# Queries and keys loaded as dims by tokens, and row maxima taken over two PSUM banks at once

**Profiler page.** The page is one execution under the profiler, slowest core; times in us unless marked ns, Lnnn a source line. Parts: engine busy times, 40 slices in busy tenths (PEclk is TensorE's granted clock), DMA queues, the critical chain, the costliest instruction groups (busy, mean ns, idle before and its releaser), DMA issues.

```text
span 639.5 us, 10827 instructions
## 1 busy us (share of the span) xinstructions
PE 625.6 (98%) x3313; PEld 552.5 (86%) x3313; DVE 409.8 (64%) x741; ACT 393.0 (61%) x604; POOL 368.2 (58%) x260
## 2 busy tenths in 40 slices
PE   8899999999999999999999999999999999999996
PEld 6689999999999989888888888888878888889885
DVE  6686868686777777443335777326777447877682
ACT  3567777777777779454445665446656463767761
POOL 3576989898989864375555444554445814332321
PEclk9999999999999999999999999999999989999999
DMA  7885768695969743344454545363534647999710
GB/s 173 149 183 144 174 165 200 145 232 128 229 138 201 165 129 79 91 135 128 115 153 143 165 131 164 131 221 124 156 120 138 227 182 241 405 397 400 277 48 26
DMA packets 98076, 111.18 MB, mean 174 GB/s; under 512 B 36849, under 2 KB 63819, under 8 KB 98044
## 3 DMA queue, kind: packets, MB, share of 16 engines
q1 hardware_dynamic: 95522, 106.12, 58.4%
q0 software_dynamic: 1600, 3.10, 1.3%
q10 hardware_dynamic: 922, 1.57, 1.2%
HBM read 76.58 MB, written 13.45 MB: 141 GB/s over the span
## 4 chain that ended last, share of the span: by engine, by line
PE 57%; issue 20%; POOL 12%; DMA 4%; DVE 3%; SPq 2%; ACT 1%; POOLq 1%; ACTq 0%; DVEq 0%
PE value_ps L757 14%; POOL wo_lo L1797 7%; PE bank L1005 6%; PE work_ps L708 5%; PE bank L831 5%; PE score_ps L732 5%; PE score_ps L739 5%; POOL wi_lo L1793 4%; PE bank L1045 3%; DMA raw_k<-in_k 3%; PE bank L1016 3%; PE work_ps L693 2%; PE bank L991 1%; SPq L399 1%; PE bank L842 1%
## 5 line engine op out<-in xcount | busy, mean ns | idle before, releaser
L1764 POOL TENSOR_TENSOR probs_lo<-probs,probs_hi 128x772 fp32r<-128x772 f32 x84 | 159.6, 1903 | 34.3 <-ACT probs L1122 34.3
L1797 POOL TENSOR_TENSOR wo_lo<-raw_rows,wo_hi 128x512 fp32r<-128x512 f32 x48 | 62.2, 1295 | 82.8 <-ACT wo_hi L1190 82.7
L1120 ACT ACTIVATE probs_hi<-score_ps 128x768 fp32r<-128x768 f32 x96 | 78.4, 817 | 50.4 <-PE score_ps L739 49.9
L1388 DVE TENSOR_REDUCE half_max<-work_ps 128x1 f32<-128x384 f32 x180 | 96.2, 553 | 20.1 <-PE work_ps L708 15.2
L1491 DVE TENSOR_TENSOR gf<-bank,sig 128x512 f32<-128x512 f32 x48 | 33.2, 691 | 96.7 <-ACT sig L1204 96.7
L1793 POOL TENSOR_TENSOR wi_lo<-raw_rows,wi_hi 128x512 fp32r<-128x512 f32 x48 | 70.2, 1462 | 40.7 <-ACT wi_hi L1143 38.7
L1204 ACT ACTIVATE sig<-bank 128x512 f32<-128x512 f32 x48 | 28.7, 598 | 99.6 <-PE bank L831 99.6
L1122 ACT ACTIVATE probs<-score_ps 128x768 f32<-128x768 f32 x96 | 77.8, 811 | 0.0
L757 PE MATMUL value_ps<-probs_hi,v_hi 128*128 128x386 f32 x192 | 66.6, 347 | 1.2 <-DVE un L1419 0.8
L757 PE MATMUL value_ps<-probs_lo,v_hi 128*128 128x386 f32 x192 | 66.3, 345 | 0.0
L708 PE MATMUL work_ps<-k_mask,q_mask 76*128 76x384 f32 x184 | 64.2, 352 | 1.7 <-DVE half_max L1388 1.1
(11 more groups left out here) (242 smaller groups left out, 1386.2 us busy)
## 6 DMA issues: line engine op xcount, KB each, us to landing
w_raw<-in_moe_w SPq DMA_DIRECT2D x8, 2048.0 KB, 13.0
raw_rows<-in_moe_w_in SPq DMA_DIRECT2D x48, 256.0 KB, 2.7
raw_rows<-in_moe_w_out SPq DMA_DIRECT2D x48, 256.0 KB, 2.7
w_raw<-in_moe_w SPq DMA_DIRECT2D x16, 512.0 KB, 3.6
w_more<-in_moe_w SPq DMA_DIRECT2D x4, 2048.0 KB, 13.4
q_hh<-hi_rows SPq DMA_DIRECT2D x30, 192.0 KB, 3.5
expert_rows<-pad_rows SPq DMA_DIRECT2D x19, 257.0 KB, 4.9
raw_q<-in_q SPq DMA_DIRECT2D x16, 192.0 KB, 3.4
```

What stands on the lines that cost most here:

```text
L1120: act.activation(probs_hi[s % RING][:, :, 0:HALF], score_ps[s % 2][:, :, 0:HALF], ACT.Exp, scale=float(D) ** -0.5)
L1388: dve.tensor_reduce(half_max[a][:, x, h:h + 1], ps, AX.X, ALU.max).then_inc(work_free, 1)
L1764: pool.tensor_tensor(probs_lo[s % RING][:], probs[s % 2][:], probs_hi[s % RING][:].bitcast(F32), ALU.subtract).then_inc(probs_ready, 1)
L1797: pool.tensor_tensor(wo_lo[:, s, :], raw_out[:, s, :], wo_hi[:, s, :].bitcast(F32), ALU.subtract).then_inc(wo_ready, 1)
```

**Starting point.**

- time, median of 3 runs: 641.69 us (640.4 to 643.17)
- the profiled execution, its own time: 641.3 us
- its span in the trace: 639.5 us
- TensorE busy (matmul): 625.6 us, 98%
- VectorE, ScalarE, GpSimd busy: 409.8, 393.0, 368.2 us
- 0 to 20 us: TensorE, VectorE, ScalarE, GpSimd busy: 16.73, 13.82, 6.73, 6.70 us
- 20 to 40 us: the same: 18.10, 13.81, 12.07, 11.87 us
- 160 to 190 us: the same: 30.00, 22.33, 23.29, 26.94 us
- 220 to 250 us: the same: 28.84, 22.54, 25.67, 17.96 us
- granted TensorE clock, 0 to 520 us: 1.00 of full speed

**Computes.**

```python
# attention: B, H, S, D = 2, 8, 768, 64; proj is 64 x 6
q_bits = (einsum('bhsd,dk->bhsk', q, proj) > 0)          # likewise k_bits
q_bucket = sum(q_bits * 2 ** arange(6))                  # likewise k_bucket
scores = q @ k.T / sqrt(D); scores = where(q_bucket == k_bucket, scores, -1e9)
attn = exp(scores - max(scores)); attn = attn / (sum(attn) + 1e-9)
x = (attn @ v), heads side by side: 1536 x 512
# dense layer
h = x @ w_in; x = (h * sigmoid(h)) @ w_out               # 512 -> 2048 -> 512
# layer of 8 experts, for tokens with x @ w_skip > 0; e is the best expert by x @ w_gate
out = x + softmax_weight[e] * (relu(x @ w1[e]) @ w2[e])  # 512 -> 1024 -> 512, other tokens: out = x
```

**Change tried.** The host hands over q and k as dims by tokens (two heads on the 128 partitions), so the T items go; ScalarE makes the high part from the loaded tile, GpSimd the low part. For the first pair, J is one matmul of the unsplit tiles. An M tile fills both banks of `work_ps`, and one VectorE instruction takes the maximum of both; its two matmuls stand side by side, usually seven places from the next two. Four of the twelve `probs_lo` of a pair are made by VectorE, from a full exponential that ScalarE writes over the scores in PSUM; the scores two steps later wait for it. Loads, spreads and constants are issued in another order.

```diff
+STEP_ITEMS = [[], [], [], _J[0:2], _J[2:4], _M[0:4], _M[4:6], _M[6:10], _M[10:12],
+              _MT[0:1] + _M[12:14], _M[14:18], _M[18:20]]
+LEFT_ITEMS = [_M[20:22], _M[22:24] + _MT[1:2]]
...
-PLACES = [(5, 5), (4, 4), (2, 4), (0, 2), (0, 3, 9), (3, 4, 8), (1, 4, 7), (0, 3, 4),
-          (0, 3, 8, 9), (2, 4, 7), (0, 4, 7), (0, 2, 6)]
+PLACES = [(), (), (), (2, 6), (2, 6), (1, 1, 8, 8), (5, 5), (2, 2, 9, 9), (6, 6),
+          (3, 7, 7), (3, 3, 9, 9), (6, 6)]
+LEFT_PLACES = [(3, 3), (0, 0, 8)]
+HIGH_AT = (2, 3), (0, 2)
+LOW_AT = (2, 3), (1, 2)
+LOW_ON_DVE = (4, 5, 8, 9), (1, 2, 3, 4), (1, 3, 5, 7, 8, 9, 10, 11)
...
-                for raw, rows, signal in ((raw_q, q_t, s[0]), (raw_k, k_t, s[1])):
-                    for a in (0, 1):
-                        sp.dma_start(raw[:, :, a, :], rows[:, bass.ds(head + a, 1), :].rearrange("p o (j d) -> p (o j) d", d=D)).then_inc(signal, 16)
+                for raw, rows, signal in ((raw_q, q, s[0]), (raw_k, k, s[1])):
+                    sp.dma_start(raw[:], rows[bass.ds(head * D, P), :]).then_inc(signal, 16)
...
-                    for j in range(3):
-                        rows = raw[:, 3 * h + j].rearrange("p a d -> p (a d)")
-                        last = pe.transpose(bank[:, j * P:(j + 1) * P], rows, ident)
+                    last = pe.matmul(bank[:, 0:HALF], proj_f[:, "qk".index(x), :], raw[:, cols], start=True, stop=True)
                 elif kind == "J":
...
                 pe.wait_ge(exp_done, STEPS * p + s + 1)
+                if s >= 2 and s - 2 in LOW_ON_DVE[kind]:
+                    wait_low(pe, p, s - 2, kind)
...
-                act.copy(hi_rows[:, "qk".index(x), h * HALF:(h + 1) * HALF],
-                         work_banks(p, idx)[0][:, 0:HALF]).then_inc(hi_ready, 1)
+                    act.copy(hi_rows[:, "qk".index(x), cols], raw[:, cols]).then_inc(hi_ready, 1)
...
-                act.wait_ge(probs_ready, STEPS * p + s + 1)
-                act.activation(probs[s % 2][:, :, 0:HALF], score_ps[s % 2][:, :, 0:HALF], ACT.Exp,
+                on_dve, turn = low_turn(p, s, kind)
+                if on_dve:
+                    full = score_ps[s % 2]
+                else:
+                    act.wait_ge(probs_pool, turn + 1)
+                    full = probs[LOW_ON_POOL[kind].index(s) % 2]
+                act.activation(full[:, :, 0:HALF], score_ps[s % 2][:, :, 0:HALF], ACT.Exp,
...
-                    dve.tensor_reduce(half_max[a][:, x, h:h + 1], ps, AX.X, ALU.max).then_inc(work_free, 1)
+                    dve.tensor_reduce(row_max[a][:, x:x + 1], work_ps[:, :, 0:HALF], AX.XY, ALU.max).then_inc(work_free, 2)
...
+                dve.tensor_tensor(probs_lo[s % RING][:, :, 0:HALF], score_ps[s % 2][:, :, 0:HALF],
+                                  probs_hi[s % RING][:, :, 0:HALF].bitcast(F32), ALU.subtract).then_inc(probs_dve, 1)
...
+                    pool.tensor_tensor(lo_rows[:, j, cols], raw[:, cols], hi_rows[:, j, cols].bitcast(F32),
+                                       ALU.subtract).then_inc(lo_ready, 1)
```

More of the change, by code:

```diff
@@ L70 @@
 C_N = C_SLOT + P
-_T = [("T", 0, x, h) for x in "qk" for h in (0, 1)]
+_X = [(x, h) for x in "qk" for h in (0, 1)]
 _J = [("J", 0, x, h) for x in "qk" for h in (0, 1)]
@@ L86 @@
 TODO = [range(int(a), int(b)) for a, b in zip(_ENDS[:-1], _ENDS[1:])]
-FIRST_ITEMS = _T + [_J[0], _J[2], _J[3], _J[1]] + _M[:2 * KT] + _MT[0:1] + _M[2 * KT:] + _MT[1:2]
+LEFT = int(_ENDS[-1])
+LEFT_TODO = [range(LEFT, LEFT + len(LEFT_ITEMS[0])), range(LEFT + len(LEFT_ITEMS[0]), NI)]
+FIRST_ITEMS = _J + _M[:2 * KT] + _MT[0:1] + _M[2 * KT:] + _MT[1:2]
 AHEAD = FIRST_ITEMS.index(_MT[0]) + 1
@@ L93 @@
 _FIRST = [(0, i) for i in range(AHEAD, NI)]
[L94 to L97, removed]
+_OWN_CUTS = [0, 4, 6, 10, 13]
+_SECOND = [(1, i) for i in range(LEFT)]
+_CUTS = [0, 2, 4, 8, 12, 16, 19, 23, LEFT]
+FIRST_TODO = ([_FIRST[a:b] for a, b in zip(_OWN_CUTS[:-1], _OWN_CUTS[1:])]
+              + [_SECOND[a:b] for a, b in zip(_CUTS[:-1], _CUTS[1:])])
 def item_of(p, idx):
@@ L105, in at, with low_turn @@
     return (FIRST_AT if isinstance(p, int) and p == 0 else AT)[item]
-PLACES = [(5, 5), (4, 4), (2, 4), (0, 2), (0, 3, 9), (3, 4, 8), (1, 4, 7), (0, 3, 4),
-          (0, 3, 8, 9), (2, 4, 7), (0, 4, 7), (0, 2, 6)]
-LEFT_PLACE = 3
-NTI = len(_T)
-VALUES_AT = 6
+PLACES = [(), (), (), (2, 6), (2, 6), (1, 1, 8, 8), (5, 5), (2, 2, 9, 9), (6, 6),
+          (3, 7, 7), (3, 3, 9, 9), (6, 6)]
+LEFT_PLACES = [(3, 3), (0, 0, 8)]
+NX = len(_X)
+FIRST, STEADY, LAST = range(3)
+HIGH_AT = (2, 3), (0, 2)
+LOW_AT = (2, 3), (1, 2)
+VALUES_AT = 6, 3
+LOW_ON_DVE = (4, 5, 8, 9), (1, 2, 3, 4), (1, 3, 5, 7, 8, 9, 10, 11)
+LOW_ON_POOL = tuple(tuple(s for s in range(STEPS) if s not in mine) for mine in LOW_ON_DVE)
+def low_turn(p, s, kind):
+    on_dve = s in LOW_ON_DVE[kind]
+    of = LOW_ON_DVE if on_dve else LOW_ON_POOL
+    return on_dve, len(of[STEADY]) * p + of[kind].index(s)
 LAG = 2
@@ L372, in features_to, with parts_to @@
             part_to(queue, k_mask[u][a], 0, hi_rows, 1, a, feature_in[a])
[L374 to L379, removed]
+        def parts_to(queue, u, a, which=range(5)):
+            parts = ((q_hh, 0, hi_rows, 0), (q_hh, 1, hi_rows, 0), (k_hl, 0, hi_rows, 1),
+                     (q_lm, 0, lo_rows, 0), (k_hl, 1, lo_rows, 1))
+            for i in which:
+                dst, below, rows, j = parts[i]
+                part_to(queue, dst[u][a], below, rows, j, a, score_in[a])
         def query_masks_to(queue, u, first=False):
@@ L458, in attention_loads @@
                     load_next_v(p, u, next_hp)
+                spread_feature(p + 1, 1 - u, 0, "q")
                 lay_shift(p, u, 1)
-                spread_features(p + 1, 1 - u)
+                spread_feature(p + 1, 1 - u, 1, "q")
+                for a in (0, 1):
+                    spread_feature(p + 1, 1 - u, a, "k")
                 if not first:
                     gather_sums(p - 1)
+                spread_parts(p + 1, 1 - u, 0)
+                if not first:
+                    store_inverse(p - 1)
                 spread_query_masks(p + 1, 1 - u)
                 spread_key_masks(p + 1, 1 - u)
-                if not first:
-                    store_inverse(p - 1)
-                spread_parts(p + 1, 1 - u, 0)
                 if not first:
@@ L719, in prep, with scores @@
                 last.then_inc(work_full, 1)
-            def scores(p, u, s):
+            def scores(p, u, s, kind):
                 a, j = divmod(s, KT)
@@ L743, in scores, with values @@
                     yield
-            def values(p, u, s, first=False):
+            def values(p, u, s, kind):
                 a, j = divmod(s, KT)
@@ L748, in values @@
                     pe.wait_ge(v_ready, 2 * p + 2)
-                pe.wait_ge(probs_ready, STEPS * p + s + 3)
+                wait_low(pe, p, s, kind)
                 hi, lo = probs_hi[s % RING], probs_lo[s % RING]
                 for h in (0, 1):
-                    if j == 0 and not (first and a == 0):
+                    if j == 0 and not (kind == FIRST and a == 0):
                         pe.wait_ge(sums_read, 4 * p + 2 * a - 1 + h)
@@ L761, in values, with pair @@
                         yield
-            def pair(p, u, first=False, with_prep=True):
+            def pair(p, u, kind=STEADY):
+                first, with_prep = kind == FIRST, kind != LAST
                 for s in range(STEPS):
@@ L783, in pair @@
                     prepare(0)
-                    for _ in scores(p, u, s):
+                    for _ in scores(p, u, s, kind):
                         place += 1
@@ L787, in pair @@
                     if s >= LAG:
-                        products = values(p, u, s - LAG, first)
+                        products = values(p, u, s - LAG, kind)
                     elif not first:
-                        products = values(p - 1, 1 - u, STEPS - LAG + s)
+                        products = values(p - 1, 1 - u, STEPS - LAG + s, STEADY)
                     else:
@@ L818, in _ @@
             pe.wait_ge(zeros_ready, NZERO)
-            pair(0, 0, first=True)
+            pe.wait_ge(proj_ready, 1)
+            pair(0, 0, kind=FIRST)
             with pe.Fori(0, PAIRS // 2 - 1) as it:
@@ L822, in _ @@
                 pair(2 * it + 2, 0)
-            pair(PAIRS - 1, 1, with_prep=False)
+            pair(PAIRS - 1, 1, kind=LAST)
             def hidden(n, c, s):
@@ L904, in _ @@
             for s in (STEPS - 2, STEPS - 1):
-                for _ in values(PAIRS - 1, 1, s):
+                for _ in values(PAIRS - 1, 1, s, LAST):
                     pass
@@ L1098, in _, with split_high @@
         def _(act):
-            def split_high(p, idx):
-                _, _, x, h = item_of(p, idx)
-                if idx == 0 and not (isinstance(p, int) and p == 0):
+            def split_high(p, x):
+                if x == "q" and not (isinstance(p, int) and p == 0):
+                    act.wait_ge(qk_in, 32 * p)
                     for a in (0, 1):
```

(90 more changed lines are left out.)

117 lines of the change are left out of this document (56 added, 61 removed).

**Estimate beforehand.** The prediction took in-order TensorE to set the pace in the attention. From 641.7 us it took 9 for transposes and 2 at the start, and added 3.5 for waits: about 634 us, range 627 to 641.

**After the run.** The edit cost 5.8% of the run time.

The kernel became slower: 678.37 us (median of 4 runs, 677.23 to 682.71) against 641.05 us before. The ratio is 1.0585, with a 95% interval of 1.0543 to 1.0627. The profiled execution took 679.33 us; its span is 677.5 us, 38.0 us over that of before.

The account below looks back on a forecast made before the run.

Parts of the forecast that it names:

- Transposes gone, 9 us: Attention loop: removing two groups of six q and k transposes per pair, seven pairs, saves TensorE about 9 us.
- The waits for the joined maximum, 0.5 us per pair more: Attention loop: TensorE waits for VectorE's maximum over both banks, 0.5 us per pair more than before, 3.5 us in all.
- The way to the other side: Attention loop: waits over 1.7 us per pair make the kernel slower, for example 647 us; slower by over 0.5%: 0.11.
- The normalisation as a short piece: VectorE in the loop: normalisation between maxima makes TensorE wait, counted with copies and low parts within 0.5 us per pair.
- The start, 2 us back: Before the first mask matmul (10.84 us): transposes and the high/low split go, gaining 2 us.
- GpSimd gets room: GpSimd in the attention: with eight of twelve low parts left it has room; no time given.
- the rest only moves earlier: Dense and expert parts after the attention: they only move earlier; no term in the sum.
- the rival for the loop: Attention loop: time lost to VectorE's low parts, normalisation and late copies; pair above 32.3 us, kernel above 670; no chance given.

**Why the prediction was wrong.**

Forecast were 634 us, faster by about 7; measured were 678.37 us, slower by 37.3. By the traces, some 30 of the 44 us between the two lie in TensorE's waits within the pairs of heads (seven pairs, 4.3 us each beyond what the forecast put down), and some 13 at the start (10.9 us lost where 2 were to be gained).

The main cause of the loss is that TensorE, which works in order, now waits for VectorE all through the attention, and the largest part of it is the maximum taken over both banks at once: with a maximum per bank again and nothing else undone, the kernel took 657.95 us, which is 20.4 of the 37.3 us (one run). The mask tile fills the only two banks that preparation has. Before, TensorE filled one while VectorE read the other, and the tile in the other bank gave VectorE that much slack. Now neither can be refilled until one instruction of 0.95 us has read both.

Point by point:

- *Transposes gone, 9 us.* The mechanism was right: a pair of heads has 158 matmuls instead of 170, and the twelve transposes that went had cost 1.33 us. (The two value products around six transposes start 0.76 us apart; the 0.58 us that the prediction gives for them run from the first transpose to the next product. Its 0.66 us for six stand.) The gain was hidden beneath 5.26 us of waits per pair (0.4 before).
- *The waits for the joined maximum, 0.5 us per pair more.* This is the term that failed. The prediction worked out that a tile needs 1.57 us and gets 1.59, called that no slack, and then priced it as if most tiles would just make it. In the changed kernel a tile needed 1.62 us, and 1.73 us once it had waited, since it then also pays about 0.1 us for weights loaded after the wait; and two of the distances in a pair are eight matmul starts, 1.42 us, and not nine. Whatever else VectorE does in between comes on top. Measured were 5.26 us of waits per pair, 4.8 more than before: about 3.4 us at the mask matmuls, 1.4 us at the first value product of a head. The way to the other side that the prediction named, waits of over 1.7 us per pair with 647 us, is what happened, at nearly three times the size; of the example given for it, the scores waiting for VectorE's low parts and the maxima holding TensorE, only the maxima came.
- *The normalisation as a short piece.* It was counted among the short delays of VectorE. In the changed kernel its two instructions took 2.01 and 1.29 us in a pair (1.06 and 0.65 before). Before and after they end about 0.42 us after the GpSimd instruction that runs when they start; now the first starts 0.24 us into one of 1.83 us (before: 0.36 us into one of 1.01 us), and the second 0.13 us into one of 1.01 us (before: 0.23 us from the end of one). With a maximum per bank and the mask matmuls apart, moving the two to a stretch in which GpSimd is idle brought the kernel from 657.14 to 649.83 us, or by 5.4 us if each is taken against the kernel before that ran beside it; so this is 5 to 7 us, the second part. The Trainium skill, in "SBUF — State Buffer", section "Who interferes with whom", says that a VectorE instruction with two inputs in SBUF contends with a GpSimd instruction that reads SBUF, and that the order of issue decides which of the two blocks the other; the trace agrees, with 1.97 us behind a GpSimd instruction and 1.15 us for two while GpSimd was idle.
- *The copies of the value sums.* They were late by 0.8 us for the same reason, a maximum in front of them. On top of the moved normalisation, putting one of them first was worth about 2 us more (647.68 us) and moved part of the wait to the maxima behind it.
- *The start, 2 us back.* The first mask matmul did come 2.9 us earlier, but the prediction stopped there. The first scores wait for copied rows and started 1.5 us later, after 3.85 us of idle TensorE; its granted clock went from 1.00 to 0.50 and stayed there until 38 us. The waits for the joined maxima stand in this stretch too, three of them 1.12 us long, and the clock fell again between 55 and 59 us. The first value sums were copied at 52.4 us instead of 41.5. Issuing the second head's copies later brought the scores to 16.30 us, but the clock fell as before and the time stayed at 678.64 us; a maximum per bank brought the copy to 44.7 us. How much of that is the clock and how much the waits was not separated.
- *GpSimd gets room, the rest only moves earlier.* GpSimd's busy share fell from 58% to 52%, and what follows the attention takes 380 us in both; neither was worth anything.

With a maximum per bank, the mask matmuls apart, and the normalisation and one copy moved, the kernel still took 647.68 us, 1.3% over the one before (1.0109 to 1.0151): in its trace, whose span is 5.1 us over that of before, 2.7 us lie at the start, 1.3 us in the loop and 1.2 us behind it. These pieces were not tested. VectorE's new low parts, the rival for the loop, hardly show as a wait of their own: TensorE waited for them once, 0.4 us, near the end of the attention. But one of them also stands in front of a pair's first maximum, for which TensorE then waits 0.3 us. Giving them back to GpSimd was not tried.

**What to carry to other kernels.**

When two buffers feed an engine that works in order, joining their two readers into one instruction saves time on the reader and takes the second buffer away; price it as the full chain (fill, read, signal) against the distance to the next fill, and add every other piece of work that the reader may have in front. A chain that comes out even on paper, like 1.57 against 1.59 us here, is a chain that waits, and a wait made this one longer (1.73 us). And the length of an instruction is not its own: ask what the neighbour that shares its memory path (here GpSimd) will be doing at its new place.

**What the runs showed of the hardware.**

- VectorE's normalisation with both inputs in SBUF took 0.60 to 2.22 us for the same shape: 0.60 to 0.62 us with GpSimd idle, and otherwise mostly until 0.41 to 0.42 us after the end of the GpSimd instruction that was running when it started. With a maximum per bank and the mask matmuls side by side, the second of a pair started 0.11 us before the end of one GpSimd instruction, and ended (after 1.51 us) 0.41 us after the next. The copies from PSUM (0.54 to 0.57 us) and the maxima from PSUM kept their length beside GpSimd.
- A matmul that has waited for a semaphore takes about 0.1 us more to the next start than one that has not (0.28 us against 0.177 in the kernel with a maximum per bank and the mask matmuls apart), because its weights are not loaded ahead: in the changed kernel the weight load of the mask matmul of 130.47 us starts with it, while that of the one of 126.22 us, which follows without a wait, starts 0.17 us before it.
- In TensorE's idle stretch of 3.85 us the granted clock fell to 0.50 (1.2 GHz); it stayed there until 38 us, while the waits for the maxima went on, and was back at 1.00 once the matmuls followed each other again. It also fell where the idle stretch was shorter: with the second head's copies later, after an idle stretch of 1.60 us. The Trainium skill, in "TensorE: Matmul & The Clock Gate", section "What's actually happening", says that the clock is set by how busy TensorE has been; the trace agrees, with 0.93 of full clock in 16 to 18 us, where no matmul ran, and 0.50 from 18 us on.
